# Gated layer: the second block's narrow product in one piece ahead of the fourth product

### What does this kernel compute?

```python
qn = q / (norm(q, axis=1) + 1e-06); kn = k / (norm(k, axis=1) + 1e-06)
a = softmax(kn.transpose(0, 2, 1) @ qn / tau)     # 2 batches, 6016 tokens, 256 channels
x = (v @ a).reshape(12032, 256)
h = x @ w_in                                      # 256 -> 2048
x = (h - tanh(h)) @ w_out                         # 2048 -> 256
gate = sigmoid(x @ w_gate)                        # 256 -> 1536
val = x @ w_val
out = (gate * val) @ w2_out                       # 1536 -> 256
```

### Which lines change?

In a gated quad both halves of the second block's narrow product now stand ahead of m4, and m1 and m5 of the next quad follow directly behind m4. Before, one half stood ahead of m4, and the other between m1 and m5.

```diff
                     if before.ph == "A":
-                        down21(before, (0,))
+                        down21(before, BOTH)
                     else:
-                        out2(before, (0,))
+                        out2(before, BOTH)
                     m4(Q)
                     if after is not None:
                         m1(after)
-                    if before.ph == "A":
-                        down21(before, (1,))
-                    else:
-                        out2(before, (1,))
-                    if after is not None:
                         m5(after)
```

### What does the profiler show before the change?

The page is one execution under the profiler, slowest core; times in us unless marked ns, Lnnn a source line. Parts: engine busy times, 40 slices in busy tenths (PEclk is TensorE's granted clock), DMA queues, the critical chain, the costliest instruction groups (busy, mean ns, idle before and its releaser), DMA issues.

```text
span 2151.6 us, 27748 instructions
## 1 busy us (share of the span) xinstructions
PE 2142.3 (100%) x9613; PEld 1803.1 (84%) x9613; DVE 1419.4 (66%) x2147; ACT 1301.7 (60%) x2205; POOL 321.8 (15%) x471
## 2 busy tenths in 40 slices
PE   9999999999999999999999999999999999999999
PEld 7788888888988888888898888888898888888888
DVE  7676666666866666666557777777786666666654
ACT  6776656666765555554557666666676555455554
POOL 0532121121660000000053000000067000000000
PEclk9999999999999999999999999999999999999999
DMA  8101211111111010110111101101111001010000
GB/s 318 45 24 51 69 50 63 55 57 64 45 62 40 1 39 1 40 37 1 64 40 52 40 1 40 40 1 37 59 45 62 34 6 40 1 40 31 7 20 18
DMA packets 58124, 93.54 MB, mean 43 GB/s; under 512 B 4480, under 2 KB 32640, under 8 KB 57984
## 3 DMA queue, kind: packets, MB, share of 16 engines
q1 hardware_dynamic: 56976, 89.41, 12.2%
q10 hardware_dynamic: 1008, 2.36, 0.3%
HBM read 67.11 MB, written 24.64 MB: 43 GB/s over the span
## 4 chain that ended last, share of the span: by engine, by line
PE 98%; DVE 1%; ACT 0%; DMA 0%; POOL 0%; issue 0%; ACTq 0%; DVEq 0%
PE ring L367 52%; PE acc L367 42%; PE acc L552 2%; PE ring L552 2%; PE ring L613 1%; DMA qk_raw<-k 0%; POOL w L512 0%; ACT w_raw L828 0%; DVE xp L1245 0%; PE ring L579 0%; DVE raw L1237 0%; ACT out_sb L1110 0%; ACT w L842 0%; DVE s_sb L1162 0%; DVE gp L1306 0%
## 5 line engine op out<-in xcount | busy, mean ns | idle before, releaser
L367 PE MATMUL ring<-xp,w 128*128 128x512 f32 (+1 forms) x5040 | 1269.8, 387 | 0.4 <-DVE work L1260 0.3
L367 PEld LDWEIGHTS ring<-xp,w 128*128 128x128 f32 x5040 | 945.7, 188 | 178.8 <-DVE ring L1252 1.3
L367 PE MATMUL acc<-gp,wo 128*128 128x512 f32 (+1 forms) x4032 | 1032.4, 386 | 1.7 <-DVE gp L1306 1.0
L367 PEld LDWEIGHTS acc<-gp,wo 128*128 128x128 f32 x4032 | 756.0, 188 | 146.6 <-DVE gp L1306 3.4
L1260 DVE TENSOR_TENSOR work<-ring,work 128x512 f32<-128x512 f32 (+1 forms) x240 | 163.3, 680 | 244.6 <-PE ring L367 242.9
L975 ACT ACTIVATE gp<-work 128x512 fp32r<-128x512 f32 (+1 forms) x144 | 89.9, 624 | 316.9 <-DVE work L1286 316.9
L1252 DVE TENSOR_TENSOR ring<-ring,work 128x512 f32<-128x512 f32 (+1 forms) x240 | 165.0, 688 | 158.7 <-PE ring L367 157.9
L1306 DVE TENSOR_TENSOR gp<-work,gp 128x512 fp32r<-128x512 f32 (+1 forms) x240 | 169.0, 704 | 101.2 <-ACT gp L975 92.1
L1311 DVE TENSOR_TENSOR gp<-work,gp 128x512 fp32r<-128x512 f32 (+1 forms) x240 | 165.3, 689 | 102.6 <-ACT gp L983 102.6
L906 ACT ACTIVATE work<-ring 128x512 f32<-128x512 f32 (+1 forms) x240 | 141.3, 589 | 106.8 <-PE ring L367 106.6
L900 ACT ACTIVATE ring<-ring 128x512 f32<-128x512 f32 (+1 forms) x240 | 137.5, 573 | 16.2
(11 more groups left out here) (106 smaller groups left out, 1528.3 us busy)
## 6 DMA issues: line engine op xcount, KB each, us to landing
raw<-v_t SPq DMA_DIRECT2D x20, 512.0 KB, 5.1
x_kept<-out_sb SPq DMA_DIRECT2D x20, 512.0 KB, 2.9
raw<-x_kept SPq DMA_DIRECT2D x20, 512.0 KB, 4.9
out_t<-out_sb SPq DMA_DIRECT2D x20, 512.0 KB, 3.0
wo_raw<-w_out SPq DMA_DIRECT2D x28, 256.0 KB, 2.9
qk_raw<-q SPq DMA_DIRECT2D x25, 256.0 KB, 2.7
qk_raw<-k SPq DMA_DIRECT2D x24, 256.0 KB, 2.9
qk_raw<-q SPq DMA_DIRECT2D x14, 384.0 KB, 6.8
```

The source lines that it names most:

```text
L367: ins = nc.tensor.matmul(out, w[c][a], x[c][d], start=first and n == 0, stop=last and n == len(terms) - 1, skip_group_check=True)
```

### How long did it take before?

| what | value |
|---|---|
| time, median of 3 runs | 2153.24 us (2153.01 to 2153.95) |
| profiled execution | 2153.42 us, span 2151.6 us |
| PE busy | 2142.3 us (100%), 9613 matmuls |
| DVE busy | 1419.4 us (66%) |
| ACT busy | 1301.7 us (60%) |
| idle before matmuls ring<-xp,w and acc<-gp,wo | 0.4 us and 1.7 us |
| seed (L900), ACT | 240 of 573 ns, 137.5 us |
| granted TensorE clock | 9 tenths or more in all 40 slices |

### What happened to the run time?

The edit cost 2.0% of the run time.

The changed kernel takes 2195.57 us (median of 3 runs, 2195.47 to 2196.0) against 2153.24 us: the ratio is 1.0198, 95% interval 1.0184 to 1.0212. That is 42.3 us more. The profiled execution took 2196.0 us with a span of 2194.2 us, 42.6 us more than the span before.

The account below looks back on a forecast made before the run. The prediction took TensorE to bound the kernel where the change acts. It added 44 us of seed waits and 2 us for pair ends to 2153.2 us, giving 2199 us, range 2188 to 2207.

Parts of the forecast that it names:

- The size of one wait: In front of m6 in a gated step, a seed starting 0.21 us later should lose 0.31 us instead of 0.10 us.
- The number of waits: Of the 144 gated steps, the 143 with a successor each lose 0.31 us at m6, 44 us in all.
- The allowance for pair ends: At the eleven ends of block pairs, extra ScalarE and VectorE copies may delay u4 and m7: 2 us in all.
- The chain: In the next step, m6 waits for ScalarE's seed copy and the seed for m1's end; cover falls from 1.36 to 0.68 us.
- Nothing could be gained: TensorE's matmuls already run without a gap, with 2.1 us idle before the two big groups, so almost nothing can be saved.
- the wait of m4 for VectorE's sum c22: In the gated step, the later m4 removes a wait that is already covered; no time was counted for it.
- The rival by which the seed's release is hidden behind queued matmuls: At m6, queued matmuls hide the seed's release, leaving only 2.1 us of idle to win: about 2152 us; no separate chance.
- the narrow product in one piece is itself dearer: Rival set up for the follow-up runs, not the prediction: six narrow matmuls in one piece cost TensorE more; no chance given.

### Why was the prediction right?

- **Main cause.** The change costs 42.3 us (2153.24 to 2195.57 us) because ScalarE's seed copy has one product less of TensorE's work to run behind. m6 adds to a bank that the seed must read first, and the seed waits for m1 and, through ScalarE's sigmoid sig2, for m4. The change moves both one product (0.68 us) closer to m6: behind m1 two products (1.36 us) ran before, and now only m5 (0.68 us) does. Weight loads of m6 then wait for the seed 133 times, and each gated step takes 7.78 instead of 7.48 us. With half of another narrow product put between m5 and m6, and everything else as changed, the waits for the seed vanished, the step was 7.48 us again and the kernel took 2162.01 us. With one single matmul put back ahead of m5 it took 2167.26 us. Eight steps that have an attention product between m5 and m6 lost nothing.

- **The size of one wait was right.** The prediction worked out 0.31 us from a place of the old trace where seed and m5 started together and 0.10 us was lost, plus 0.21 us for the later start. Measured were 0.30 us: the seed started 0.21 us after m5 (m5 starts 6 x 0.2267 us after 814.34, at 815.70; the seed at 815.91).

- **The number of waits was somewhat too high.** The prediction took all 143 gated steps with a successor. The trace shows 133 waits. Eight of the ten others have a piece of the attention product between m5 and m6 and two have a few small matmuls of the attention there, which the prediction overlooked although the kernel's loop shows them. 143 x 0.31 = 44 us became 133 x 0.30 = 39.9 us.

- **The allowance for pair ends was about right.** 2 us were set for late u4 and m7; ten pair ends cost 0.28 us more each, 2.8 us. The total of 2199 us was thus 3.4 us too high, inside the range of 2188 to 2207.

- **The chain was told with one input, and it has two.** The prediction said that the seed needs the end of m1. It also needs sig2, which needs the end of m4, and the change moved m4 one product closer to m6 as well. Both inputs arrive together, before the change and after it, so the sum did not suffer; that was luck, for the prediction never looked at m4. As an explanation it was half: with m1 alone put earlier the kernel still took 2195.8 us, and with m4 alone put back 2193.3 us. A repair by their order has to move both.

- **Nothing could be gained.** Before the change TensorE followed matmul on matmul, 0.227 us apart, and the wait of m4 for VectorE's sum c22 was already covered (L1260 stands for 0.3 us of idle time on the page before). The rival by which the seed's release is hidden behind queued matmuls (2152 us) did not come about: PEld shows the wait, 0.42 us long, at 133 steps. That the narrow product in one piece is itself dearer was excluded: with it in one piece and the seed covered, the step is 7.48 us.

### What carries over to other kernels?

When TensorE is dense, a block of matmuls placed between a producer and its reader is the cover of a round trip through another engine, and moving it costs the uncovered rest, once per step (here 0.30 us, 133 times). Before moving it, write down for each wait of TensorE the whole chain behind it (here m4 to sig2 to seed, and m1 to seed, both to m6), with the time from the last matmul's start to the release, and compare it with the matmuls left in between: if two chains tie, undoing one of them repairs next to nothing. Look for such a loss in the idle time of the weight loads and in the step from one repetition to the next; the busy share of matmuls stays at 100%.

### What did the runs show of the hardware?

- From the start of the last matmul of a product to the start of a ScalarE copy that waits for it, 0.43 to 0.44 us pass. In the kernel with m4 early, where m1 alone is the late input, the last matmul of m1 begins at 822.68 (822.23 plus 2 x 0.2267 us) and the seed at 823.11. In the changed kernel they begin at 815.47 (814.34 plus 5 x 0.2267 us) and 815.91, and sig2 begins at 815.22, 0.43 us after m4's last matmul at 814.79.
- From the end of one ScalarE operation to the start of the next that waits for its result, 0.09 us pass (824.05 to 824.14), while operations whose inputs are already there start before the record of the one ahead has ended (the copy at 823.60 in the kernel with m4 early, where the seed's record runs to 823.69). The 0.09 us look like slack in a timeline and are none.
- From the end of the seed to the first weight load of m6, 0.05 us pass (816.49 to 816.54). Of the 0.42 us that PEld then stood idle, 0.30 us is lost to the matmuls; with 0.20 us idle, 0.09 us is lost. So, as an estimate from these two pairs, about 0.11 us of idle weight loading costs nothing here.
